# A three-pass fp32 attention and two MLPs on one core: shared part tiles, more raw buffers, an unrolled first block

### What does this kernel compute?

```python
qn = q / (norm(q, axis=1) + 1e-6)          # q, k, v: 1 x 6016 x 256, norms over the tokens
kn = k / (norm(k, axis=1) + 1e-6)
s = kn.transpose(0, 2, 1) @ qn / tau       # 256 x 256
a = softmax(s, axis=-1)
x = (v @ a).reshape(6016, 256)
h = x @ w_in                               # 256 -> 2048
x = (h * clip(h + 3, 0, 6) / 6) @ w_mid    # 2048 -> 256 (moe_w_out)
g, u = x @ w_gate, x @ w_val               # 256 -> 1536 each
out = (g * sigmoid(g) * u) @ w_out         # 1536 -> 256
```

### What was edited?

The parts of k and q go to one tile of four slots a token, k already split by channel tile (first k tile, q high, second k tile, q low), so that one 512-column matmul makes the gram and the high score. There are four raw buffers, three part buffers and two buffers of squares; the first four q loads are issued by ScalarE, and the sums of squares stand in PSUM. Half of win's remainders move from GpSimd to VectorE, the rest wait for the last chunk. In the last two chunks the gram matmuls come first, the other products after them; softmax, transposes and eff go by halves. wout is cut by channel tile, its high part on ScalarE. The loop's first block is unrolled, with waits by rows of mid and wout and by eff columns, and takes in casts of mid, gate, val and wout. The loads of gate and val wait for the last chunk.

```diff
-    FINAL = [CH, 2]
+    FINAL = [2, CH]
...
+    RAWS = 4
+    PARTS = 3
+    SQUARES = 2
+    WARM = 8
+    HELD = len(FINAL)
+    K0, QH, K1, QL = range(4)
...
+        Y = [ctx.enter_context(nc.psum_tensor(f"y{n}", [P, 512], F32)) for n in range(CT)]
+        H, X2 = ps, [pair[:, n, :] for n in range(CT)]
+        sums = pair[:, :, :].rearrange("p b (t c) -> p (b t) c", c=C)
+        A = ps[0:2]
+        GRAM = [A[0][:, 0:C], A[1][:, C:2 * C]]
+        S_HIGH = [A[0][:, C:2 * C], A[1][:, 0:C]]
+        S_REST = [ps[2 + m][:, 0:C] for m in range(CT)]
...
+        def split_channels(nat):
+            return nat.rearrange("p t (c m) -> p t m c", m=CT)
...
+        def k_part(b, n, h):
+            pairs = parts[b][:, 0:n, :, :].rearrange("p t (m s) c -> p t m s c", s=2)
+            return pairs[:, :, :, 0, P * h:P * (h + 1)]
...
+                slot = c % RAWS
+                if c >= RAWS:
+                    sp.wait_ge(chunk_cut, c - RAWS + 1)
+                    sp.wait_ge(squared, c - RAWS + 1)
+                sp.dma_start(k_raw[slot][:, 0:n, :], k_v[:, t0:t0 + n, :])\
+                    .then_inc(k_loaded[slot], 16)
+                if c >= RAWS:
+                    sp.dma_start(q_raw[slot][:, 0:n, :], q_v[:, t0:t0 + n, :])\
+                        .then_inc(q_loaded[slot], 16)
...
-            for n in range(IN_PIECES):
+            pool.wait_ge(chunk_cut, CHUNKS)
+            for n in range(IN_EARLY, IN_PIECES):
                 pool.wait_ge(win_hi_ready, n + 1)
-                lo_pieces(win_raw, win_hi, win_lo, n, 1)
+                cols = slice(PIECE * IN_ORDER[n], PIECE * (IN_ORDER[n] + 1))
+                pool.tensor_tensor(win_lo[:, cols], win_raw[:, cols],
+                                   win_hi[:, cols].bitcast(F32), ALU.subtract)\
+                    .then_inc(win_lo_late, 1)
...
+            t0 = 0
+            for c, n in enumerate(chunk_tokens[0:RAWS]):
+                act.dma_start(q_raw[c][:, 0:n, :], q_v[:, t0:t0 + n, :]).then_inc(q_loaded[c], 16)
+                t0 += n
+            act.dma_start(tau_t[:, :], tau.partition_broadcast(P)).then_inc(tau_loaded, 16)
...
-            act.wait_ge(k_sq_ready, CT)
+            act.wait_ge(k_sq_ready, 1)
+            nc.scalar.activation(score[:, 0, :], S_HIGH[0], ACT.Copy).then_inc(high_copied, 1)
+            act.wait_ge(k_sq_ready, 2)
             nc.scalar.activation(k_norms[:, :], k_sq[:, :], ACT.Sqrt).then_inc(k_norms_ready, 1)
+            nc.scalar.activation(score[:, 1, :], S_HIGH[1], ACT.Copy).then_inc(high_copied, 1)
...
-                                     scale=-1.0, bias=score_min[:, m:m + 1],
+                                     scale=inv_k[:, m:m + 1], bias=exp_bias[:, m:m + 1],
                                      accum_out=exp_sum[:, m:m + 1])\
                     .then_inc(exp_ready, 1)
-            act.wait_ge(e_transposed, 1)
-            nc.scalar.activation(e_t_hi[:, :, :], ET[:, :].rearrange("p (t c) -> p t c", t=CT),
-                                 ACT.Copy).then_inc(e_hi_ready, 1)
+                act.wait_ge(e_transposed, m + 1)
+                nc.scalar.activation(e_t_hi[:, :, P * m:P * (m + 1)], ET[m], ACT.Copy)\
+                    .then_inc(e_hi_ready, 1)
             cut_v(0, BLOCK)
...
+            def wout_rows(n):
+                act.wait_ge(wout_loaded, 16)
+                rs = slice(4 * n, 4 * n + 4)
+                nc.scalar.activation(by_tile(wout_hi[:, rs, :]), split_channels(wout_raw[:, rs, :]),
+                                     ACT.Copy).then_inc(wout_hi_ready, 1)
...
-            def body(i, w, after):
+            def body(i, w, after, opening=False):
...
                 for t in range(FT1 - AHEAD):
                     relu_tile(i, t, t, w, slot_of(t), slot_free(i, t) if t else None)
+                    if opening and t in (0, 1):
+                        mid_rows(2 + t)
+                    elif opening and t in (7, 8, 9):
+                        wout_rows(t - 7)
                 if not last:
...
+            for c, n in enumerate(chunk_tokens):
+                chunk(c, n)
+                looped = c - len(FIRST)
+                if 0 <= looped < LOOPED and looped % 2:
+                    win_remainder(looped // 2)
...
+            dve.wait_ge(gram_done, 1)
+            for m in range(CT):
+                nc.vector.tensor_tensor_reduce(
...
+                dve.wait_ge(high_copied, m + 1)
+                dve.wait_ge(score_done, m + 1)
+                step(nc.vector.tensor_tensor(score[:, m, :], S_REST[m], score[:, m, :], ALU.add))
...
                     if t in (1, 3) and not last:
                         transpose_v(i + 1, t // 2, after)
+                    if opening and t in (0, 2):
+                        round_half(gate_hi, gate_raw, gate_loaded, t // 2)
+                    elif opening and t in (4, 6):
+                        round_half(val_hi, val_raw, val_loaded, t // 2 - 2)
...
+            body(0, BLOCK, BLOCK, opening=True)
+            with dve.Fori(1, BLOCKS - 2) as i:
...
+            pe.wait_ge(consts_ready, 1)
+            keep_busy(WARM, ones)
...
+            def k_hi(b, t, m):
+                return parts[b][:, t, K1 if m else K0, 0:P]
...
+                moved = parts[b][:, t, QH:QH + 2, :] if m else parts[b][:, t, K0:K0 + 2, :]
+                return nc.tensor.matmul(A[m][:, :], k_hi(b, t, m), moved,
+                                        start=c == 0 and t == 0, stop=final,
+                                        skip_group_check=True)
...
+                nc.tensor.matmul(S_REST[m], k_hi(b, t, m), parts[b][:, t, QL, :],
+                                 start=c == 0 and t == 0, stop=False, skip_group_check=True)
+                return nc.tensor.matmul(S_REST[m], parts[b][:, t, K1 if m else K0, P:2 * P],
+                                        parts[b][:, t, QH, :], start=False, stop=final,
+                                        skip_group_check=True)
...
-                                                skip_group_check=True)
+                        with_gram(c, t, m, False)
+                        last = score_rest(c, t, m, False)
...
+                if c < 2:
+                    keep_busy(3, ones)
...
+            held = list(range(CHUNKS - HELD, CHUNKS))
+            for c in held:
+                pe.wait_ge(chunk_cut, c + 1)
+                for t in range(chunk_tokens[c]):
+                    for m in range(CT):
+                        last = with_gram(c, t, m, c == CHUNKS - 1 and t == chunk_tokens[c] - 1)
+            last.then_inc(gram_done, 1)
...
+            for m in range(CT):
+                for c in held:
+                    for t in range(chunk_tokens[c]):
+                        ended = c == CHUNKS - 1 and t == chunk_tokens[c] - 1
+                        last = score_rest(c, t, m, ended)
...
+                last.then_inc(score_done, 1)
+                if m == 0:
...
+                    nc.tensor.matmul(Q_ROW[:, 0:C], ones[:, :],
+                                     q_diag[:, :, :].rearrange("p m c -> p (m c)"),
+                                     start=True, stop=True).then_inc(q_row_ready, 1)
...
+            keep_busy(2, ident, A[1])
+            transpose_e(0)
+            keep_busy(1, ident, A[1])
...
+                m, n = w // (EFFS // CT), w % (EFFS // CT)
...
+                if w == 1:
+                    transpose_e(1)
...
+                if m == 0:
+                    early = min(CT * (n + 1), IN_EARLY)
+                    pe.wait_ge(win_lo_ready, early)
+                    if CT * (n + 1) > IN_EARLY:
+                        pe.wait_ge(win_lo_late, CT * (n + 1) - IN_EARLY)
...
-                down(i, m_tile(j, last), n_tok, wout_hi, wout_lo, j, slot_of(ring_m(j)), Y, grouped, j == 0,
+                down(i, m_tile(j, last), n_tok, wout_hi, wout_lo, j, slot_of(ring_m(j)), Y, straight, j == 0,
                      j == FT2 - 1)
...
+            def eff_columns(f):
+                pe.wait_ge(eff_lo_ready, EFFS // CT + f // 4 + 1)
+            def mid_rows(f):
+                pe.wait_ge(w_lo_ready, f * C // PIECE + 1)
+            def wout_rows(j):
+                pe.wait_ge(w_lo_ready, VAL_CUT + j * C // PIECE + 1)
...
+                if opening:
+                    pe.wait_ge(eff_lo_ready, EFFS // CT + 2)
+                    mid_rows(0)
```

More of the change, by code:

```diff
@@ L51, in attention_mlp_mlp @@
     CHUNKS = len(chunk_tokens)
-    assert sum(chunk_tokens) == TPP and LOOPED % 2 == 0 and len(FIRST) % 2 == 0
-    PAIRS = (len(FIRST) // 2, (len(FIRST) + LOOPED) // 2)
+    assert sum(chunk_tokens) == TPP
+    RAWS = 4
[4 more added lines that the diff above has]
+    K0, QH, K1, QL = range(4)
     VDMA = 16 * GROUPS
@@ L95, in attention_mlp_mlp @@
     IN_PIECES = CT * F1 // PIECE
+    IN_ORDER = [t * (F1 // PIECE) + n for n in range(F1 // PIECE) for t in range(CT)]
+    IN_EARLY = IN_PIECES // 2
     assert IN_PIECES == LOOPED and F1 % PIECE == 0
@@ L133, in attention_mlp_mlp @@
```

(236 more changed lines are left out.)

188 lines of the change are left out of this document (79 added, 109 removed).

### Where does the old version spend its time?

How to read it: one execution, slowest core, us unless ns; L and a number is a source line. 1 busy time by engine, 2 the same in 40 slices (tenths; PEclk the granted TensorE clock), 3 DMA queues, 4 the chain that set the end, 5 groups by cost and what they waited for, 6 DMA issues and landing times.

```text
span 1187.2 us, 14574 instructions
## 1 busy us (share of the span) xinstructions
PE 1171.8 (99%) x5270; PEld 982.6 (83%) x5270; DVE 578.8 (49%) x846; ACT 498.6 (42%) x818; POOL 63.1 (5%) x51
## 2 busy tenths in 40 slices
PE   7999999999999999999999999999999999999998
PEld 6887888888888888888888888888888888888998
DVE  6787535535534534533543543553553553553443
ACT  6764434434434533433433442442442443343342
POOL 2449000000000000000000000000000000000000
PEclk9999999999999999999999999999999999999999
DMA  7760001001000000000000000100100100000000
GB/s 258 267 227 19 1 1 35 0 0 35 0 0 20 15 0 18 18 0 18 18 0 13 23 0 0 35 0 0 35 0 0 31 0 0 18 1 1 19 1 14
DMA packets 59250, 33.80 MB, mean 28 GB/s; under 512 B 50528, under 2 KB 54368, under 8 KB 59232
## 3 DMA queue, kind: packets, MB, share of 16 engines
q1 hardware_dynamic: 59232, 33.56, 9.5%
HBM read 27.39 MB, written 6.16 MB: 28 GB/s over the span
## 4 chain that ended last, share of the span: by engine, by line
PE 95%; DVE 2%; ACT 1%; issue 1%; DMA 0%; SPq 0%; DVEq 0%; ACTq 0%
PE ps L795 53%; PE ps L829 37%; PE ps L715 2%; PE ps L719 2%; PE ps L724 1%; DVE act_full L642 0%; ACT act_hi L466 0%; DVE eff_lo L619 0%; DVE val_hi L611 0%; DMA q_raw<-in_q 0%; DVE act_lo L631 0%; DVE v_t L584 0%; ACT mid_hi L444 0%; DVE q_parts L510 0%; DVE gate_hi L611 0%
## 5 line engine op out<-in xcount | busy, mean ns | idle before, releaser
L466 ACT ACTIVATE act_hi<-act_full 128x512 fp32r<-128x512 f32 (+1 forms) x336 | 209.4, 623 | 371.9 <-DVE act_full L651 206.7
L631 DVE TENSOR_TENSOR act_lo<-act_full,act_hi 128x512 fp32r<-128x512 f32 (+1 forms) x336 | 235.7, 702 | 233.2 <-ACT act_hi L466 233.2
L651 DVE TENSOR_TENSOR act_full<-factor,ps 128x512 f32<-128x512 f32 (+1 forms) x144 | 97.5, 677 | 232.9 <-PE ps L795 232.8
L642 DVE SCALAR_TENSOR_TENSOR act_full<-factor,ps 128x512 f32<-128x512 f32 (+1 forms) x192 | 128.9, 671 | 104.1 <-ACT factor L452 103.2
L452 ACT ACTIVATE factor<-ps 128x512 f32<-128x512 f32 (+1 forms) x192 | 112.7, 587 | 122.2 <-PE ps L795 122.1
L829 PE MATMUL ps<-act_hi,mid_hi 128*128 128x512 f32 (+1 forms) x384 | 148.4, 387 | 2.4 <-DVE act_lo L631 2.3
L795 PE MATMUL ps<-vt_hi,eff_hi 128*128 128x512 f32 (+1 forms) x384 | 147.8, 385 | 0.0
L795 PE MATMUL ps<-vt_hi,eff_lo 128*128 128x512 f32 (+1 forms) x384 | 147.7, 385 | 0.0
L829 PE MATMUL ps<-act_hi,mid_lo 128*128 128x512 f32 (+1 forms) x384 | 147.7, 385 | 0.0
L458 ACT ACTIVATE factor<-ps 128x512 f32<-128x512 f32 (+1 forms) x144 | 84.7, 588 | 148.0 <-PE ps L795 147.9
L829 PE MATMUL ps<-act_lo,mid_hi 128*128 128x512 f32 (+1 forms) x384 | 145.7, 385 | 0.0
(11 more groups left out here) (93 smaller groups left out, 1345.7 us busy)
## 6 DMA issues: line engine op xcount, KB each, us to landing
v_nat<-in_v SPq DMA_DIRECT2D x44, 128.0 KB, 2.5
out<-y_nat SPq DMA_DIRECT2D x44, 128.0 KB, 2.1
k_raw<-in_k SPq DMA_DIRECT2D x10, 512.0 KB, 3.9
q_raw<-in_q SPq DMA_DIRECT2D x10, 512.0 KB, 4.8
win_raw<-in_moe_w_in SPq DMA_DIRECT2D x8, 256.0 KB, 5.0
mid_raw<-in_moe_w_out SPq DMA_DIRECT2D x4, 512.0 KB, 7.6
gate_raw<-in_moe_w_gate SPq DMA_DIRECT2D x2, 768.0 KB, 5.5
val_raw<-in_moe_w_val SPq DMA_DIRECT2D x2, 768.0 KB, 8.0
```

Source lines behind the costliest of these rows:

```text
L466: nc.scalar.activation(act_hi[:, slot, 0:w], act_full[t % 2][:, 0:w], ACT.Copy)\
L631: nc.vector.tensor_tensor(act_lo[:, slot, 0:w], act_full[t % 2][:, 0:w], act_hi[:, slot, 0:w].bitcast(F32), ALU.subtract)\
L642: nc.vector.scalar_tensor_tensor(act_full[t % 2][:, 0:w], factor[:, 0:w], 1.0, H[bank_of(b)][:, 0:w], ALU.min, ALU.mult)\
L651: nc.vector.tensor_tensor(act_full[t % 2][:, 0:w], factor[:, 0:w], H[bank_of(b + 1)][:, 0:w], ALU.mult)\
```

### How long did it take before?

| | before |
|---|---|
| median of three runs | 1189.16 us (1189.1 to 1189.49) |
| profiled execution: time, span | 1189.11 us, 1187.2 us |
| busy: PE, DVE, ACT, POOL | 1171.8, 578.8, 498.6, 63.1 us |
| granted TensorE clock, mean | 0.999 |
| chain that ended last: PE, DVE, ACT, issue | 95%, 2%, 1%, 1% |
| PE waits for the q remainder (L510) | 6.9 us, 3 times |

### Did it help?

Change in run time: -0.7%.

| | before | after |
|---|---|---|
| median | 1189.13 us, 4 runs | 1181.1 us (1180.45 to 1181.39), 4 runs |
| ratio | | 0.993, 95% interval 0.9917 to 0.9942 |
| profiled span | 1187.2 us | 1179.6 us |
| busy PE, DVE, ACT, POOL | 1171.8, 578.8, 498.6, 63.1 us | 1160.5, 581.0, 490.3, 46.3 us |

What follows compares the result with a forecast made beforehand. The prediction took TensorE (99% busy) to bound the kernel. Its terms, 8.5 + 3 + 5.8 + 1.5 = 18.8 us saved from 1189.13 us, gave 1170.4 us, between 1163 and 1179, with a 0.94 chance of faster.

Steps and rivals of the forecast that it cites:

- Pace of the first stage: In the q and k stage, contiguous k instead of stride two: 0.50 us a channel tile instead of 0.59, saving 8.5 us.
- That VectorE limits nearly as much: In the q and k stage, VectorE needs 4.0 us for a chunk of four tokens, as 8 x 0.50 is.
- Start of the first stage: Earlier loads through four raw buffers shorten the start by some 2 us; the shared limit takes about that back.
- First stage and softmax together: 8.5 us from the q and k stage; 3 us from norms under the held products and softmax by halves.
- Folding and first block: At 84 to 110 us, 3.8 us lost; the unrolled block with finer waits may return 1.5.
- wout: In the down matmuls, contiguous wout weights bring six from 1.40 us towards mid's 1.36, returning 5.8 us.
- The rival named in the forecast: First stage keeps its old pace; GpSimd's late remainders stall the first block about 10 us: 1192 us; chance of slower 0.04.

### Why was the prediction wrong?

The main cause: the change brought two costs that the forecast sum put at nothing, and they took back over half of the 18.8 us. First, VectorE stands 6.38 us at the start for tau: with that wait moved behind the last chunk alone the kernel took 1175.27 us, against 1181.1 as changed and 1189.13 before. Second, the folding of the attention into the first weight and the first block together take 6.0 us longer than before, where a gain of 1.5 had been forecast: with the casts of gate and val in the first block cut to eight columns the kernel took 1178.17 us, with these casts put back into the folding 1178.75.

- **Pace of the first stage: right, even low.** The forecast was 0.50 us instead of 0.59 for a channel tile, with k no longer read by a stride of two; the trace shows 0.467. The strided gram matmul did hold most of the excess: its 256 columns took 0.21 us, 256 columns now take 0.12. That VectorE limits nearly as much was right too: two chunks of four tokens take it 7.4 us (22.90 to 30.30), TensorE 16 x 0.467 = 7.5.
- **Start of the first stage: the step that failed first.** The forecast gave the earlier loads 2 us and let a limit of TensorE and VectorE take them back; it had no term for the load of tau. The change issues that load from ScalarE behind four q loads, beside k loads from SyncE: it landed after 9.74 us, before after 2.9 (issued first, read 60 us later). VectorE waits for it behind the first chunk and stood 6.38 us. Moving that wait alone brought the folding and the first block forward by 6.3 to 6.4 us and the time down by 5.8.
- **First stage and softmax together:** 8.5 + 3 = 11.5 us forecast, a lead of 7.3 us measured at the first folding matmul, 13.7 with tau's wait moved. Without that wait these terms were too small by 2 us. The two were not measured apart.
- **Folding and first block: the term with the wrong sign.** The forecast left the folding as it was and gave the first block 1.5 us back for finer waits. From the first folding matmul to the unbroken run of 42 upward matmuls in the first block the changed kernel takes 64.9 us, the old one 58.9: 6.0 us lost, 2.8 in the folding (13.8 us against 11.0) and 3.2 in the block (51.1 against 47.9). The forecast priced none of what the block took in: four casts of gate and val on VectorE, where one had stood, and two of mid and three of wout on ScalarE.
- **The block's share is mostly the VectorE casts.** Cut to eight columns, they leave the block at 48.5 us; with three of them put back into the folding the block takes 48.8 and the folding 14.4. ScalarE's casts were not tried alone.
- **In the folding** the change put the cuts of v between the remainders of the folded weight. Two cuts took 2.38 us beside GpSimd, and TensorE waited 1.31 us for the remainder behind them. With GpSimd's weight remainders left out the two took 1.28 us and the folding 12.7, so 1.1 of the 2.8 us hang on GpSimd. The other 1.7 stay open; moving the cuts back wasn't tried.
- **GpSimd beside VectorE is the largest cost left, but not shown to be one that the change added.** With GpSimd's weight remainders left out alone the kernel took 1173.31 us, with tau's wait moved as well 1168.58. VectorE's act_lo, the remainder of a tile of activations for which TensorE waits in the block, then stays at 0.69 us instead of up to 1.68, and folding and block take 57.3 us instead of 64.9. But the old kernel's act_lo was held up more (1144 ns on average against 998), so the 7.8 us are what is to be had there, and not what was lost; the old kernel was not measured without these remainders. The Trainium skill, GPSIMD Engine Reference, Specifications, says that GpSimd's SBUF interfaces are shared with VectorE, with contention for VectorE instructions with two SBUF inputs or in a two-port mode. The trace agrees: act_lo reads two SBUF tiles and was held up; the remainders of the folded weight, with one input in PSUM, took 743 ns beside GpSimd and 746 without.
- **wout: right.** 0.04 x 12 x 12 = 5.8 us were forecast for contiguous weights; behind the first block's mark the span gains 7.6 - 1.3 = 6.3.

The sum closes: 18.8 forecast; minus 4.2 up to the folding (11.5 - 7.3), minus 7.5 behind it (1.5 + 6.0), plus 0.5 of wout gives 7.6, the difference of the spans. The rival named in the forecast, that GpSimd's remainders stall the first block by 10 us, had the right place but the wrong mechanism: TensorE's waits there ended with act_lo, not with a late remainder. Its 1192 us is also more than its terms add up to: without the 8.5 and the 1.5, and with 10 us lost, 1189.2 - 3 - 5.8 + 10 = 1190.4.

### What carries over to other kernels?

Before an engine waits in program order for a tiny load, look at what is queued ahead of it: put the load first, or its first reader last (the second is what was tried here). When work moves into a block that seemed to have slack, price it with the durations that it has beside the engines running there, not with those of a quiet stretch, and do not take a small operation for a cheap one: eight columns cost 1.25 us there. When leaving work out gains much, look whether the old kernel paid for it too before calling it the cause of a loss. Compare positions of the same instruction in both traces, mark by mark: a lead that shrinks between two marks names the stage to look into.

### What did the hardware show that was not expected?

Tau, 0.5 KB in all, took 9.7 us to land behind and beside larger loads, 2.9 us when issued first. A VectorE operation with both inputs in SBUF, or a cast from SBUF to SBUF, that began while a GpSimd operation on SBUF ran waited for the end of that one: act_lo went from 0.69 to as much as 1.68 us, a cast of 1,536 columns from 0.95 to 2.04, one of eight columns from 0.16 to 1.25. What is added is up to 1.1 us, and not a factor. A gram matmul whose 256 columns were read with a stride of two held TensorE for 0.21 us, contiguous ones 0.12.

TensorE's granted clock fell to its lower level (0.50, 1.2 GHz) twice in the changed kernel: within the wait of 4.74 us (until 13.83 us) that VectorE's stand at tau brought TensorE, and, for some 3 us, after a gap of 1.92 us in the first block. Windows of the changed kernel show it (busy and count of PE, PEld, DVE, ACT, POOL, then clock):

```profile
15.00:17.50 2.50, 2.50 (x11) 2.21 (x10) 2.50 (x4) 0.47 (x1) 0.00 (x0) 0.50 0.80 306
...
100.00:102.00 2.00, 0.72 (x2) 0.66 (x3) 2.00 (x3) 0.00 (x0) 2.00 (x2) 0.83 0.00 0
102.00:104.00 2.00, 2.00 (x6) 1.52 (x6) 1.30 (x3) 1.12 (x2) 2.00 (x3) 0.50 0.45 104
```

In the kernel before a gap of 1.87 us at 92.9 us was not followed by a fall (1.00 from 94 to 96 us). The second fall does not explain the longer block: with tau's wait moved the clock read 1.00 from 57 to 130 us, and folding and block still took 64.9 us.
